# Attention and two Strassen-like MoE layers on one core: four array corners for the mixed scores, ScalarE and a product reordered

### What does this kernel compute?

```python
def attn(q, k, v):                      # (2, 8, 576, 64), float32
    # pooled: q, k, v averaged over 4 neighbours -> 144 positions, full softmax attention,
    # result repeated 4 times
    # local: softmax attention with mask |i - j| < 4 over the 576 positions
    return repeat(sm_attn(q_d, k_d, v_d), 4) + local

x = attn(q, k, v) as (1152, 512)
h = x @ w_in                            # (512, 2048)
g = where(h > 0, h, exp(min(h, 0)) - 1)
x = g @ w_out                           # (2048, 512)
p = probs / (probs.sum(-1) + 1e-9)      # 4 experts
out = sum_e p[:, e] * (relu(x @ w1[e]) @ w2[e])    # w1 (512, 1024), w2 (1024, 512)
```

### What does the change do?

Three parts. First, in the mixed blocks the pooled score of query tile 1 goes to PSUM bank 3 with the two heads' output halves swapped, and tile 2 takes slot 1 of bank 0. The masks and the first local score of span 2 (swapped halves) come ahead of those of span 1. VectorE takes the pooled maxima in two reductions, ScalarE reads bank 3 for slot 2, the turns read the slots in the new order, and the copies of the turned pooled weights are six and not two. Second, ScalarE makes the high part of group g-1 (`elu_hi`) ahead of the attention's steps of group g, for g from 1 to 7. Third, in `block7` the first half (`k = 0`, three of its six matmuls) of the third product of pair 0 comes ahead of the fourth product, the rest behind it.

```diff
--- before.py
+++ after.py
@@ -104,6 +104,18 @@
 def part_of(h, j):
 
     return slice(QT * h, QT * (h + 1)) if j < 2 else slice(QT * (1 - h), QT * (2 - h))
+
+
+def pooled_slot(t, mode):
+
+    return t if mode == ALONE else (0, 2, 1)[t]
+
+
+def pooled_place(slot, mode):
+
+    if mode == MIXED and slot == 2:
+        return 3, slice(0, POOLED)
+    return 0, slice(POOLED * slot, POOLED * (slot + 1))
 
 
 def score_bank(u, j, mode):
@@ -296,6 +308,10 @@
 
             return (HD ** -0.5 if isinstance(u, int) and u == 0 else 1.0) / FACTOR ** 2
 
+        def attnT_p_copies(u, mode):
+
+            return 2 * u + 2 if mode == ALONE else 6 * u + 6 - 4 * HALF_PAIRS
+
         def groups_before1(w):
             return GROUPS1 * w
 
@@ -443,15 +459,15 @@
                 if s == SPANS[j][1] - 1:
                     last.then_inc(scored, 1)
 
-            def score(u, j, mode):
-
-                bank = score_bank(u, j, mode)
+            def score(u, j):
+
+                bank = score_bank(u, j, ALONE)
                 if j == 0:
                     pe.wait_ge(qTs_ready, u + 1)
                     pe.wait_ge(kTs_ready, u + 1)
-                if mode == ALONE and 3 * u + j >= 2:
+                if 3 * u + j >= 2:
                     pe.wait_ge(exp_done, 3 * u + j - 1)
-                if mode == ALONE and j == 1:
+                if j == 1:
                     pe.wait_ge(qT_copied, u + 1)
                     pe.wait_ge(kT_copied, u + 1)
                 if j == 0:
@@ -468,15 +484,32 @@
                     for s in range(*SPANS[j]):
                         local_score(u, j, s, bank)
 
-            def local_scores(u):
+            def pooled_score(u, t):
+
+                slot_ = pooled_slot(t, MIXED)
+                bank, cols = pooled_place(slot_, MIXED)
+                for h in range(2):
+                    rows = slice(HD * h, HD * (h + 1))
+                    last = nc.tensor.matmul(psum[part_of(h, 1 if slot_ < 2 else 2), bank, cols],
+                                            qTs[slot(u)][rows, PQ * t:PQ * t + QT], kTs[slot(u)][rows, :], start=True, stop=True)
+                if t == NPQ - 1:
+                    last.then_inc(scored, 1)
+
+            def mixed_scores(u):
 
                 banks = [score_bank(u, j, MIXED) for j in range(3)]
+                pe.wait_ge(qTs_ready, u + 1)
+                pe.wait_ge(kTs_ready, u + 1)
+                nc.tensor.matmul(psum[:, banks[0], 0:64], zeros[:, 0:128], zeros[:, 0:64], start=True, stop=True)
+                for t in range(NPQ):
+                    pooled_score(u, t)
+                first, second = range(*SPANS[1]), range(*SPANS[2])
+                band_masks(2, banks[2])
+                local_score(u, 2, second[0], banks[2])
                 band_masks(1, banks[1])
-                band_masks(2, banks[2])
-                first, second = range(*SPANS[1]), range(*SPANS[2])
-                for n in range(len(second)):
-                    if n < len(first):
-                        local_score(u, 1, first[n], banks[1])
+                for n in range(1, len(second)):
+                    if n <= len(first):
+                        local_score(u, 1, first[n - 1], banks[1])
                     local_score(u, 2, second[n], banks[2])
 
             def turn_attn(u, j, mode):
@@ -490,7 +523,7 @@
                     for kc in range(2):
                         for t in range(NPQ):
                             last = nc.tensor.transpose(psum[0:PT, TURN_P_BANKS[mode][kc], 128 * t:128 * (t + 1)],
-                                                       attn_p[:, t, PT * kc:PT * (kc + 1)], ident[:])
+                                                       attn_p[:, pooled_slot(t, mode), PT * kc:PT * (kc + 1)], ident[:])
                     last.then_inc(attn_turned, 1)
                     return
                 if mode == ALONE and u == 1:
@@ -511,7 +544,7 @@
                 pe.wait_ge(v_sum_ready, u + 1)
                 pe.wait_ge(win_loaded[held(u)], 64 * loads(u))
 
-                pe.wait_ge(attnT_p_copied, 2 * u + 2)
+                pe.wait_ge(attnT_p_copied, attnT_p_copies(u, mode))
                 pe.wait_ge(attnT_copied, 2 * u + 2)
 
                 for kc in range(2):
@@ -592,23 +625,23 @@
                         turn_in(u)
                     elif g == 3:
                         pe.wait_ge(out_free, 2 * u + OUT_CREDIT)
-                        score(u, 0, MIXED)
-                        local_scores(u)
+                        mixed_scores(u)
                     elif g in (8, 10, 11):
                         turn_attn(u, (8, 10, 11).index(g), MIXED)
                     elif g == 13:
                         mix(u, MIXED)
 
-            def product2(bank, w_op, x_op, start, stop, done):
-
-                for k in range(2):
+            def product2(bank, w_op, x_op, start, stop, done, halves=range(2)):
+
+                for k in halves:
                     nc.tensor.matmul(bank, w_op[0][:, k, :], x_op[0][:, k, :], start=(start and k == 0), stop=False,
                                      skip_group_check=True)
                     nc.tensor.matmul(bank, w_op[0][:, k, :], x_op[1][:, k, :], start=False, stop=False,
                                      skip_group_check=True)
                     last = nc.tensor.matmul(bank, w_op[1][:, k, :], x_op[0][:, k, :], start=False, stop=(stop and k == 1),
                                             skip_group_check=True)
-                last.then_inc(done, 1)
+                if k == 1:
+                    last.then_inc(done, 1)
 
             def block7(w):
 
@@ -657,13 +690,15 @@
                 for p in range(PAIRS2):
                     pe.wait_ge(u2_ready, PAIRS2 * v + p + 1)
                     product2(bank(BANK_B, p), weights(1, 0, p), tokens(0, 1), False, False, p7_done)
+                pe.wait_ge(s_lo_ready, 3 * v + 3)
+                pe.wait_ge(w_ready, PAIRS2 * v + 1)
+                product2(bank(BANK_C, 0), weight_sum(S4, 0), tokens(1, 1), False, True, p3_done, (0,))
                 for p in range(PAIRS2):
                     pe.wait_ge(c22_ready, PAIRS2 * v + p + 1)
                     product2(bank(BANK_B, p), weights(1, 1, p), token_sum(T4_), False, True, p4_done)
-                pe.wait_ge(s_lo_ready, 3 * v + 3)
-                for p in range(PAIRS2):
-                    pe.wait_ge(w_ready, PAIRS2 * v + p + 1)
-                    product2(bank(BANK_C, p), weight_sum(S4, p), tokens(1, 1), False, True, p3_done)
+                product2(bank(BANK_C, 0), weight_sum(S4, 0), tokens(1, 1), False, True, p3_done, (1,))
+                pe.wait_ge(w_ready, PAIRS2 * v + 2)
+                product2(bank(BANK_C, 1), weight_sum(S4, 1), tokens(1, 1), False, True, p3_done)
 
                 def down(g, f):
 
@@ -790,40 +825,40 @@
             turn_q(0)
             turn_k(0)
             fill(FILL_SUMS, 5)
-            score(0, 0, ALONE)
+            score(0, 0)
             pe.wait_ge(band_ready, 1)
-            score(0, 1, ALONE)
+            score(0, 1)
             turn_k(1)
             pe.wait_ge(qT_copied, 1)
             turn_q(1)
-            score(0, 2, ALONE)
-            score(1, 0, ALONE)
+            score(0, 2)
+            score(1, 0)
             turn_attn(0, 0, ALONE)
             pe.wait_ge(qT_copied, 2)
             turn_q(2)
-            score(1, 1, ALONE)
+            score(1, 1)
             turn_attn(0, 1, ALONE)
             pe.wait_ge(attnT_p_copied, 2)
             turn_k(2)
             turn_attn(0, 2, ALONE)
-            score(1, 2, ALONE)
+            score(1, 2)
             turn_attn(1, 0, ALONE)
             mix(0, ALONE)
             pe.wait_ge(qT_copied, 3)
             turn_q(3)
-            score(2, 0, ALONE)
+            score(2, 0)
             turn_attn(1, 1, ALONE)
             turn_attn(1, 2, ALONE)
             pe.wait_ge(attnT_p_copied, 4)
             turn_k(3)
-            score(2, 1, ALONE)
-            score(2, 2, ALONE)
+            score(2, 1)
+            score(2, 2)
             mix(1, ALONE)
-            score(3, 0, ALONE)
+            score(3, 0)
             turn_attn(2, 0, ALONE)
             turn_attn(2, 1, ALONE)
-            score(3, 1, ALONE)
-            score(3, 2, ALONE)
+            score(3, 1)
+            score(3, 2)
             turn_attn(2, 2, ALONE)
             turn_attn(3, 0, ALONE)
             mix(2, ALONE)
@@ -881,7 +915,11 @@
                 c0, c1 = SPANS[j] if j else (0, NPQ)
                 for c in range(c0, c1):
                     stat = STATS[j].start + c - c0
-                    last = nc.scalar.activation(out[:, c, :], psum[:, bank, width * (c - c0):width * (c - c0 + 1)], ACT.Exp,
+                    if j == 0 and mode == MIXED:
+                        bank, cols = pooled_place(c, MIXED)
+                    else:
+                        bank, cols = score_bank(u, j, mode), slice(width * (c - c0), width * (c - c0 + 1))
```

(27 more changed lines are left out.)

### Where does the old version spend its time?

One profiled execution on the slowest core, in us unless ns is written; L12 is line 12 of the kernel. 1 busy time (PEld: TensorE's weight loads), 2 busy tenths in 40 slices (PEclk: granted clock), 3 DMA queues, 4 the chain that ended last, 5 costly groups with the idle time before them and its releaser, 6 DMA issues.

```text
span 638.8 us, 13097 instructions
## 1 busy us (share of the span) xinstructions
PE 629.7 (99%) x4776; PEld 583.2 (91%) x4776; DVE 350.1 (55%) x765; ACT 284.3 (45%) x786; POOL 322.4 (50%) x278
## 2 busy tenths in 40 slices
PE   8999999999999999999999999999999999999997
PEld 5789999999999999999899899899899889989986
DVE  5866556555668777764354365255265255355352
ACT  4887474756658678443062152152142142242210
POOL 3774545444487999888056065065164163260200
PEclk9999999999999999999999999999999999999999
DMA  9974625142231231221011012011011021010012
GB/s 178 183 216 111 144 67 142 66 106 66 73 126 67 66 129 69 67 67 67 0 67 67 2 66 66 0 66 66 0 66 66 0 68 64 0 67 2 0 50 99
DMA packets 51491, 46.10 MB, mean 72 GB/s; under 512 B 31616, under 2 KB 33920, under 8 KB 51456
## 3 DMA queue, kind: packets, MB, share of 16 engines
q1 hardware_dynamic: 50272, 45.34, 24.5%
q10 hardware_dynamic: 1184, 0.30, 0.2%
HBM read 43.27 MB, written 2.36 MB: 71 GB/s over the span
## 4 chain that ended last, share of the span: by engine, by line
PE 93%; SPq 2%; DVE 2%; ACT 1%; DMA 1%; issue 0%
PE psum L534 16%; PE psum L536 16%; PE psum L535 16%; PE psum L605 11%; PE psum L607 11%; PE psum L609 11%; PE psum L675 2%; PE psum L674 2%; PE psum L673 2%; SPq L329 1%; DMA h_spare<-in_q 1%; PE psum L526 1%; PE psum L519 1%; SPq L314 1%; PE psum L463 1%
## 5 line engine op out<-in xcount | busy, mean ns | idle before, releaser
L1630 POOL TENSOR_TENSOR wb_lo<-wb_raw,wb_hi 128x512 fp32r<-128x512 f32 x64 | 82.0, 1297 | 181.8 <-ACT wb_hi L913 181.6
L1439 DVE SCALAR_TENSOR_TENSOR o_acc<-psum,gate_now,o_acc 128x512 f32<-128x512 f32 x72 | 54.0, 751 | 126.0 <-PE psum L536 125.7
L536 PE MATMUL psum<-wb_hi,h_lo 128*128 128x512 f32 x288 | 112.3, 390 | 0.0
L535 PE MATMUL psum<-wb_lo,h_hi 128*128 128x512 f32 x288 | 112.2, 390 | 0.0
L534 PE MATMUL psum<-wb_hi,h_hi 128*128 128x512 f32 x288 | 112.0, 389 | 0.0
L1021 ACT ACTIVATE h_hi<-psum 128x320 fp32r<-128x320 f32 (+1 forms) x128 | 52.5, 412 | 87.3 <-DVE psum L1411 40.2
L1630 POOL TENSOR_TENSOR wa_lo<-wa_raw,wa_hi 128x512 fp32r<-128x512 f32 x60 | 77.5, 1316 | 16.5 <-ACT wa_hi L952 16.5
L1027 ACT COPY sums<-psum 128x256 f32<-128x256 f32 (+1 forms) x32 | 12.8, 400 | 154.9 <-PE psum L609 154.9
L609 PE MATMUL psum<-x_hi,wa_lo 128*128 128x256 f32 (+2 forms) x228 | 67.4, 296 | 0.0
L605 PE MATMUL psum<-x_hi,wa_hi 128*128 128x256 f32 (+2 forms) x228 | 67.3, 295 | 0.0
L607 PE MATMUL psum<-x_lo,wa_hi 128*128 128x256 f32 (+2 forms) x228 | 67.3, 295 | 0.0
(11 more groups left out here) (193 smaller groups left out, 1663.7 us busy)
## 6 DMA issues: line engine op xcount, KB each, us to landing
wa_raw<-in_moe_w_in SPq DMA_DIRECT2D x8, 1024.0 KB, 5.4
wb_raw<-in_moe_w_out SPq DMA_DIRECT2D x8, 1024.0 KB, 5.1
wa_raw<-in_moe_w SPq DMA_DIRECT2D x8, 1024.0 KB, 5.0
wb_raw<-in_moe_w SPq DMA_DIRECT2D x8, 1024.0 KB, 5.0
out<-o_acc SPq DMA_DIRECT2D x9, 256.0 KB, 2.0
v_win<-in_v SPq DMA_DIRECT2D x20, 80.0 KB, 3.5
q_in<-in_q SPq DMA_DIRECT2D x10, 144.0 KB, 4.3
v_in<-in_v SPq DMA_DIRECT2D x5, 288.0 KB
```

The source lines that it names most:

```text
L535: nc.tensor.matmul(bank_cols, w_hi(n), x_lo_(n), start=False, stop=False)
L536: last = nc.tensor.matmul(bank_cols, w_lo(n), x_hi_(n), start=False, stop=(n == chunks - 1))
L1439: nc.vector.scalar_tensor_tensor(o_acc[:, m, :], psum[:, DOWN2_BANKS[(MT * half + m) % 2], :], gate_now[:, m:m + 1], o_acc[:, m, :], ALU.m ...
L1630: nc.gpsimd.tensor_tensor(lo[:, c, :], raw[:, c, :], hi[:, c, :].bitcast(F32), ALU.subtract).then_inc(lo_ready, 1)
```

### How fast was the old version?

| what | us |
|---|---|
| median of 3 runs | 640.03 (639.89 to 640.10) |
| profiled execution, its own time | 640.57 |
| span of its trace | 638.8 |
| PE busy | 629.7 (99%) |
| DVE / ACT / POOL busy | 350.1 / 284.3 / 322.4 |
| mean granted TensorE clock, share of full speed | 1.00 |

### What was expected?

PE, busy for 99% of the span, was taken to set the end. Scores 1.2 us and third product 0.5 us summed to 1.7 us off 640.03, so 638.4 us; range 637.6 to 639.5 us.

### Did it help?

About level: a run takes 0.24% less time than it did.

The changed kernel takes 638.58 us (median of 14 runs, 638.10 to 639.17) against 640.09 us for the kernel before in as many runs beside it: a ratio of 0.9976 with a 95% interval of 0.9968 to 0.9983, or 1.5 us less (1.1 to 2.0). The profiled execution took 638.58 us.

A forecast was written before the change was run, and what follows sets the result against it.

The forecast's parts named there:

- 1.2 us of scores: Mixed blocks: spreading pooled scores over both corner pairs shortens first pooled score to next group by 0.3 us, four times.
- 0.5 us of the third product: Seven-product blocks: half a product of slack removes the wait for the sum and longer matmul, 0.16 us, three times.
- ScalarE's order: Mixed blocks: without the reorder shorter scores run into group 3's low part; with it that part comes about 0.45 us sooner.
- its row of the local scores: Mixed block, PE timeline: the local part runs on all four corners, 20 matmuls (40 records) in 0.74 us.
- The side that did not come: Mixed blocks: normalising passes the turn by 0.7 us (2.8 in all), corners overlap no better; about 642.3 us; slower 0.06.
- The feared slip of the pooled exponentials: Mixed blocks: pooled exponentials slide back 0.4 us; normalising has 0.53 us of slack before the turn, 0.3 used.

### Why was the prediction right in the time and wrong in two of its terms?

**The time.** The prediction was 638.4 us, 637.6 to 639.5, faster by over 0.2%; measured were 638.58 us and 0.24% (0.17 to 0.32%). Its sum was 1.7 us, and the traces show 1.68 us that are the change's. The agreement is partly luck: it was put together as 1.2 us of scores and 0.5 us of the third product, and it came as 1.38 us of scores and 0.30 us of ScalarE's order, with nothing from the third product. A term that brought nothing was made up for by one that had not been counted.

**Main cause: the scores.** In each of the four mixed blocks the stretch from the first pooled score to the next group fell from 1.64 us to 1.30 us; over the four blocks that is 1.38 us, four fifths of the gain. The prediction reasoned that the two straight corners were worked while the swapped ones stood idle, that these then ended last, and that an even share would take 0.3 us off; the mechanism holds and the size was 0.04 us short a block. With the pooled scores put back on two corners the stretch was 1.53 us and the kernel took 639.41 us; with only the masks and local scores put back in the old order it was 1.40 us and 639.20 us (the kernel before, timed beside both, took 640.50 us). So of 0.34 us, 0.24 come from the spread and 0.10 from the order of masks and local scores. The prediction did not tell these apart. The pooled tile that was moved got another corner and another PSUM bank at once; no run moves it to one without the other. The prediction also misread its row of the local scores: it put all 40 records into 0.74 us, but two of them start at 109.30 us, ahead of that row, so that the 40 take 0.84 us up to the next group. The Trainium skill, "TensorEngine Tiling (Array Packing)", section Key Properties, says that different tiles can load weights and multiply in parallel; the traces agree, since the same matmuls take 0.23 us (in the new order) or 0.24 us (in the old one) less when the pooled ones stand on four corners and not on two.

**Wrong step: ScalarE's order was counted as protection only.** The prediction gave it no term, and held that without it group 7 would run into the low part of group 3 (VectorE's last step on a group, which group 7 waits for) once the scores were shorter. Before the change that wait stood already in the trace, in block 0 only: 0.43 us between two starts of TensorE where the pace is 0.13 us. In block 0 the exponentials wait for VectorE's scaling of the maxima (0.37 us; not at all in the other blocks), and ScalarE's high part of group 3 stood behind them. With ScalarE's order alone put back, the step in block 0 grew to 0.82 us, because the shorter scores brought group 7 sooner while this chain of VectorE and ScalarE did not move. The three blocks behind it had no such wait: there ScalarE waits for TensorE's group 4, behind the scores (1.76 us before, 1.41 us with the shorter scores), so the low part came sooner by as much as group 7 did and ended 0.25 us ahead of it (0.24 before). The kernel took 639.58 us, against 640.50 us for the kernel before, timed beside it. So in the presence of the shorter scores the new order is worth 0.72 us. Without it the scores would have brought 0.96 us (149.42 to 148.46 us from the first product of layer 1 to the seven-product blocks) of their 1.38. The prediction's size was off too: it had the low part 0.45 us sooner by ScalarE's order, and it came 1.0 us sooner. The prediction read its rows from one of the later blocks and took them for all four.

**Wrong step: the halved third product, forecast at 0.5 us, brought nothing.** The prediction wanted half of that product ahead of the fourth one, to hide a wait for a sum made by VectorE. This is seen: the wait, worth 0.16 us, at the second pair of the fourth product is gone in each of the three seven-product blocks. What took its place is GpSimd. The stretch over these blocks up to the experts' first down product is 94.40 us before and after. GpSimd, which splits weights there, is busy for 23.8 of 24 us in the second of them. It ends its splits when it did: its next instruction behind them in the second block starts 34.88 us after the first matmul of the blocks, with the change and before. TensorE, ahead by 0.16 us a block, waits for the last split at the first down product of the second and the third block (steps of 0.18 and 0.27 us where 0.13 is the pace, and 0.11 us each in the longer matmul behind it), and then 0.16 us more than before in the experts' first block, where it needs the first layer's output split by GpSimd (a step of 0.31 us, 0.16 before; the split ends 0.24 us ahead of the matmul in both). In the second block the slack of the down product was 0.37 us before the change (split ended at 223.65 us, product at 224.02); two gains of 0.16 us and the 0.05 us from a split's end to TensorE's start use it up. With the product put back whole the kernel took 638.64 us (640.50 before) and the stretch 94.32 us. In two kernels that leave out half of GpSimd's split of the down weights (their output is not the reference's) the stretch was 93.77 us with the halved product and 94.33 us with the whole one: 0.56 us, about the size that was forecast, and 638.31 against 638.75 us in time. The error was to take a wait's price from the wait alone, and not to ask which engine ends next. The trace of before had both of what limits it: the 0.37 us of slack and a GpSimd without idle time.

**The side that did not come.** The feared slip of the pooled exponentials cost nothing: they start 0.26 us later after group 4 than before (2.97 and 2.71 us), but the normalising of the pooled weights starts 6.62 us after group 4 (6.65 before), since it waits for VectorE's reciprocals and not for the exponentials. Its slack before the turn is 0.55 us (0.53 before), where the prediction had 0.3 us of it used.

### What carries over to other kernels?

Share small matmuls over the corners of the array by the load of each corner in passes times columns, and put early the work of the corner that would end last; the price is more copies and reductions on engines that have idle time. When TensorE gains a few tenths in a place, look for the buffer waits behind it: here an order on ScalarE that had cost 0.4 us (0.30 in the step, 0.11 in the matmul behind it) would have cost 0.7 us with the shorter scores, and the two changes belonged together. Before a wait of TensorE is taken away, look up the slack of the next waits on every other engine, above all one that is as busy as GpSimd here (23.8 of 24 us): the gain is lost at the first wait whose slack is smaller.

### What did the runs show of the hardware?

In the traces, TensorE's starts are not in the program's order across corners. In the kernel before, the program has the pooled scores, then the masks of span 1 (64x64 and 64x192), then those of span 2 (64x320 and 64x64); in the trace of mixed block 2 the 64x320 masks start at 109.05 us on the idle swapped corners, ahead of the last pooled records at 109.17 and of the 64x192 masks of span 1 at 109.32. With the pooled scores on two corners and the masks of span 2 ahead, a local score starts at 107.95 while pooled records follow until 108.12. So a corner that is free took work from some instructions further on. The order still mattered: with the pooled scores on two corners, the 64x320 masks start 0.55 us after the first pooled score in the old order and 0.31 us in the new one. How far ahead TensorE can reach was not measured. The Trainium skill, "TensorE: Matmul & The Clock Gate", section The mechanism (Part 3), says that matmuls start strictly in program order; these rows show otherwise for matmuls on different corners, and the measurement decides.

A wait of TensorE cost more than its time: the matmul behind it is 0.40 us long and not 0.29, and the next one starts 0.24 us after it and not 0.13. So the waits read here, of 0.05 to 0.69 us, cost 0.11 us more each (0.05 us of waiting came to 0.16 us). The same 0.40 and 0.24 us stand at the first full-size matmul behind the 64x64 scores (110.14 and 110.39 us before). The granted clock was 1.00 throughout, the higher level of 2.4 GHz.
